# First feed-forward layer of a fused kernel: the scale moved into ScalarE's rounding copy, the shift moved behind the second product

## The chip, the cores and the metric

One core of one Trainium2 chip runs the whole program in one launch. The metric is device time in microseconds (us). The core has five instruction streams that run side by side and meet through semaphores: TensorE (PE: matmuls; PEld: its weight loads), VectorE (DVE), ScalarE (ACT), GpSimd (POOL) and SyncE (SP), which issues nearly all transfers. Each engine takes its instructions in the order in which they are written; one that waits holds all that stand behind it.

## The reference, cut to what matters

An attention stage (2 batches, 8 heads, 576 tokens, head size 64) makes x of 1152 tokens by 512. It is followed by a dense feed-forward layer, which the change touches, and by one with four weighted experts, which it doesn't:

```
h = x @ w_in                      # 1152 x 512 times 512 x 2048
r = np.maximum(h, 0.0)
g = s * (r * r) + b               # s and b are one number each
x = g @ w_out                     # 2048 x 512
...
out += p[:, e:e+1] * (np.maximum(x @ w1[e], 0.0) @ w2[e])     # four experts
```

## The kernel before, in words

All products run in float32 precision by three passes: each operand is split into a rounded part "hi" and a rest "lo", and TensorE multiplies hi by hi, hi by lo and lo by hi into one sum (`split_passes`). So each operand costs two more operations before TensorE can have it: a copy that rounds, and a subtraction.

The first layer takes the 1152 tokens in 4 tiles of 288 (`NARROW`) and the 2048 hidden features in 16 blocks of 128, which makes 64 steps (`MLP_STEPS`), n = 16 * tile + f. A step has an up product (`mlp_up`, 12 matmuls of 288 columns, line 598, into bank 4 or 5 of PSUM in turn) and a down product (`mlp_down`, 12 matmuls of 288 columns, line 619, which add to banks 0 to 3 through the 16 steps of a tile). TensorE's order is up(n), then down(n - 2), then stages of the attention that are not finished yet. Between the two products stands the elementwise work of a step:

1. ScalarE: g_full = relu(h), line 740 (`relu`).
2. VectorE: g_full = max(h, 0) * g_full, the square, line 887 (`squared`).
3. VectorE: g_full = g_full * s + b, line 890 (`affine_done`).
4. VectorE: g_hi = rounded copy of g_full, line 892 (`g_hi_done`).
5. VectorE: g_lo = g_full - g_hi, line 894 (`g_lo_done`).

up(n + 2) waits for square(n), as it writes the bank that the square reads; down(n) waits for g_lo(n). g_full and g_lo lie at one address. There are three such buffers.

At the end of a tile `finish_tile` turns banks 0 to 3 into the next layer's x: ScalarE writes the rounded part (line 747), VectorE the rest (line 901). The first down product of the next tile waits for that, bank by bank.

Weights come in chunks of 1 MB. ScalarE rounds each block of 128 x 512 (`split_hi`, line 694) two steps ahead of its use, and GpSimd subtracts (`split_lo`, line 1003). In steps 4 to 13 of the first tile VectorE does the subtraction for w_in (line 810), GpSimd that for w_out.

The attention runs in six units. Units 0 and 1 come ahead of the first layer; `whole_unit_table` puts the stages of units 2 to 5 by hand among the steps: unit 2 in the first tile (stages at steps 0 to 6), 3 and 4 in the second, 5 in the third. A unit's chain: scores (PE), maxima (DVE), exp (ACT), norm (DVE, lines 832 to 838), the same for pooled keys (exp ACT line 704, pooled norm DVE lines 852 to 858), turn (PE), turn copy (ACT line 714), pooled turn (PE line 543), its copy (ACT line 721), pooled values, values (PE), sum (DVE). "BEFORE" stages stand ahead of a step's square on VectorE (norm, pooled norm), "BEHIND" stages stand behind a step's work on each engine (maxima, exp, pooled exp, turn copy). In the first tile GpSimd has also to add up keys and values of the second batch (`pool_keys`, `pool_values`).

Behind the 64 steps come 96 steps of the experts, of 12 matmuls of 384 and 9 of 512 columns (lines 598 and 644), up to the end.

Of the kernel before, what the change touches and what calls it, by code (L numbers as in the profile page):

```python
# [8 lines left out]
F32 = mybir.dt.float32  # L9
F32R = mybir.dt.float32r  # L10
BF16 = mybir.dt.bfloat16
ALU = mybir.AluOpType
ACT = mybir.ActivationFunctionType
# [9 lines left out]
P = 128  # L23
HP = HEADS // 2
KB = D_MODEL // P
# [12 lines left out]
XB = 96  # L38
BLOCKS_PER_TILE = 3
MLP_TILES = TOKENS // (BLOCKS_PER_TILE * XB)  # L40
NARROW = BLOCKS_PER_TILE * XB
TILE = 4 * XB
TILES = TOKENS // TILE
SUB = TILE // P
F_BLOCKS = D_FF // P
# [11 lines left out]
HI, LO = 0, 1  # L57
SCALE = 1.0 / HEAD_DIM ** 0.5
MASKED = -1.0e30
DMA = 16  # L60
# [12 lines left out]
def half_count(unit, half):  # L73

    return 2 * unit + half + 1
# [67 lines left out]
def down_count(m):  # L143

    visit, f = divmod(m, E_BLOCKS)
    return MLP_STEPS + visit * (E_BLOCKS - 1 + SUB) + (f + 1 if f < E_BLOCKS - 1 else E_BLOCKS - 1 + SUB)


def o_count(n):
    return n + 1 if n < MLP_STEPS else down_count(n - MLP_STEPS)  # L150
# [22 lines left out]
def build(nc, q_d, k_d, vwin_d, vpool_d, ident_d, mask_d, win_d, wout_d, s_d, b_d, probs_d, w1_d, w2_d, out_d):  # L173
    ctx = ExitStack()
    with ctx:
        def semaphore(name):
            return ctx.enter_context(nc.semaphore(name))
# [7 lines left out]
        def region(nbytes):  # L185
            at = top[0]
            top[0] += (nbytes + 31) // 32 * 32
            assert top[0] <= nc.sbuf_top, (top[0], nc.sbuf_top)
            return at

        def tensor(name, shape, dt, at=None):
            size = int(np.prod(shape[1:])) * (2 if dt == BF16 else 4)
            at = region(size) if at is None else at
            return nc.alloc_sbuf_tensor_at(name, list(shape), dt, offset=at)
# [11 lines left out]
        x = tensor("x", x_shape, F32R, x_at)  # L206
        x_full = tensor("x_full", x_shape, F32, x_at)

        g_shapes = {3: NARROW, 2: TILE}
        g_at = region(2 * f4 * max(n * width for n, width in g_shapes.items()))  # L210
        g_hi, g_lo, g_full = {}, {}, {}
        for bufs, width in g_shapes.items():
# [4 lines left out]
            g_full[bufs] = [tensor(f"g_full{bufs}_{i}", shape, F32, at_hi[i] + f4 * width) for i in range(bufs)]  # L217
        s_col = tensor("s_col", [P, 1], F32)
        b_col = tensor("b_col", [P, 1], F32)
        probs = tensor("probs", [P, N_ROWS, EXPERTS], F32)  # L220
        prob_sum = tensor("prob_sum", [P, N_ROWS], F32)

# [40 lines left out]
        banks = ctx.enter_context(nc.psum_tensor("banks", [P, 8, 512], F32))  # L263
# [40 lines left out]
        def x_blocks(part, k, first, n):  # L304
            return x[:, first:first + n, part, k, :]
# [4 lines left out]
        def g_buffer(n):  # L310
            return (3, (n - MLP_STEPS) % 3) if n < MLP_STEPS else (2, n % 2)

        def split_passes(hi_a, lo_a, hi_b, lo_b):
# [7 lines left out]
        v_in, v1_in, sb_in, probs_in = (semaphore(n) for n in ("v_in", "v1_in", "sb_in", "probs_in"))  # L321
# [16 lines left out]
            semaphore(n) for n in ("transposed", "at_copied", "p_transposed", "p_at_copied"))  # L338
        p_out, up_copied, local_out, x_summed, x_hi_done, x_lo_done = (
            semaphore(n) for n in ("p_out", "up_copied", "local_out", "x_summed", "x_hi_done", "x_lo_done"))  # L340
        h_done, o_done, relu_done, squared, affine_done, g_hi_done, g_lo_done = (
            semaphore(n) for n in ("h_done", "o_done", "relu_done", "squared", "affine_done", "g_hi_done", "g_lo_done"))
        x2_hi_done, x2_lo_done, relu_hi_done, relu_lo_done, acc_done, probs_step = (
            semaphore(n) for n in ("x2_hi_done", "x2_lo_done", "relu_hi_done", "relu_lo_done", "acc_done", "probs_step"))
        stored = [semaphore(f"stored{row}") for row in range(N_ROWS)]
# [10 lines left out]
        def wait_weights(e, c, fb):  # L356
            e.wait_ge(w_hi_done, HI_COUNT[c, fb])
            e.wait_ge(w_lo_vector if ON_VECTOR[c, fb] else w_lo_pool, LO_COUNT[c, fb])
# [114 lines left out]
        def tensor_program(pe):  # L473
            w = Waits(pe)
# [130 lines left out]
            def mlp_down(n):  # L605
                tile, f = divmod(n, F_BLOCKS)
                c, fb = 2 * (f // CHUNK_BLOCKS) + 1, f % CHUNK_BLOCKS
                i, (bufs, gi) = c % SLOTS, g_buffer(n)
                wait_weights(w, c, fb)
                w.wait_ge(g_lo_done, n + 1)  # L610
                for d in range(KB):
                    if tile:
                        w.wait_ge(x2_lo_done, KB * (tile - 1) + d + 1)
                    elif d < 2:
                        w.wait_ge(x_summed, 4)
                    else:
                        w.wait_ge(minus_max, half_count(2, 1))
                    for j, (a, m) in enumerate(split_passes(w_hi[i], w_lo[i], g_hi[bufs][gi], g_lo[bufs][gi])):
                        done = pe.matmul(banks[:, d, 0:NARROW], a[:, fb, P * d:P * (d + 1)], m[:, 0:NARROW],  # L619
                                         start=(f == 0 and j == 0), stop=(f == F_BLOCKS - 1 and j == 2))  # L620
                done.then_inc(o_done, 1)

            def expert_up(m):
                visit, f = divmod(m, E_BLOCKS)
                e_id, tile = divmod(visit, TILES)
                up_product(MLP_STEPS + m, MLP_CHUNKS + EXPERT_CHUNKS * e_id + f // CHUNK_BLOCKS, f % CHUNK_BLOCKS,
                           TILE // XB * tile, TILE // XB)

# [59 lines left out]
        def scalar_program(act):  # L688
            w = Waits(act)
# [45 lines left out]
            def relu(n):  # L735
                bufs, i = g_buffer(n)
                w.wait_ge(h_done, n + 1)
                if n >= bufs:
                    w.wait_ge(o_done, o_count(n - bufs))
                act.activation(g_full[bufs][i][:, 0:NARROW], banks[:, 4 + n % 2, 0:NARROW],  # L740
                               ACT.Relu).then_inc(relu_done, 1)

            def finish_tile(tile):
                for d in range(KB):
                    src = banks[:, d, 0:NARROW].rearrange("p (b t) -> p b t", t=XB)
                    w.wait_ge(o_done, o_count(F_BLOCKS * (tile + 1) - 1))
                    act.activation(x_blocks(HI, d, BLOCKS_PER_TILE * tile, BLOCKS_PER_TILE), src,
                                   ACT.Copy).then_inc(x2_hi_done, 1)

            def relu_high(m):  # L750
                bufs, i = g_buffer(MLP_STEPS + m)
                w.wait_ge(h_done, MLP_STEPS + m + 1)
                w.wait_ge(o_done, o_count(MLP_STEPS + m - bufs))
                act.activation(g_hi[bufs][i][:, :], banks[:, 4 + m % 2, 0:TILE], ACT.Relu).then_inc(relu_hi_done, 1)  # L754

# [48 lines left out]
        def vector_program(dve):  # L804
            w = Waits(dve)
# [76 lines left out]
            def squared_relu(n):  # L882
                h = banks[:, 4 + n % 2, 0:NARROW]
                bufs, i = g_buffer(n)
                full, hi, lo = (t[bufs][i][:, 0:NARROW] for t in (g_full, g_hi, g_lo))
                w.wait_ge(relu_done, n + 1)
                dve.scalar_tensor_tensor(full, h, 0.0, full, ALU.max, ALU.mult).then_inc(squared, 1)  # L887
                w.wait_ge(squared, n + 1)
                w.wait_ge(sb_in, 2 * DMA)
                dve.tensor_scalar(full, full, s_col[:, :], b_col[:, :], ALU.mult, ALU.add).then_inc(affine_done, 1)  # L890
                w.wait_ge(affine_done, n + 1)
                dve.tensor_copy(hi, full).then_inc(g_hi_done, 1)  # L892
                w.wait_ge(g_hi_done, n + 1)
                dve.tensor_tensor(lo, full, hi.bitcast(F32), ALU.subtract).then_inc(g_lo_done, 1)  # L894

            def finish_tile(tile):
                for d in range(KB):
                    src = banks[:, d, 0:NARROW].rearrange("p (b t) -> p b t", t=XB)
                    first = BLOCKS_PER_TILE * tile
                    w.wait_ge(x2_hi_done, KB * tile + d + 1)  # L900
                    dve.tensor_tensor(x_blocks(LO, d, first, BLOCKS_PER_TILE), src,
                                      x_blocks(HI, d, first, BLOCKS_PER_TILE).bitcast(F32),
                                      ALU.subtract).then_inc(x2_lo_done, 1)

            def relu_low(m):
                bufs, i = g_buffer(MLP_STEPS + m)
                w.wait_ge(relu_hi_done, m + 1)
                dve.scalar_tensor_tensor(g_lo[bufs][i][:, :], banks[:, 4 + m % 2, 0:TILE], 0.0,  # L908
                                         g_hi[bufs][i][:, :].bitcast(F32), ALU.max,
# [87 lines left out]
        def gpsimd_program(pool):  # L997
            w = Waits(pool)
# [14 lines left out]
            def pool_keys(b):  # L1013
                own = HP // 2 if b == 0 else HP
                src = k_all[b][:, 0:own, REACH:REACH + SEQ].rearrange("p h (s t) -> p t h s", t=FACTOR)
                if b == 0:
                    w.wait_ge(k0_first_in, DMA)
                    w.wait_ge(k0_rest_in, DMA)
                else:
                    w.wait_ge(k1_all_in, DMA)  # L1020
                    w.wait_ge(p_scores_done, UNITS_PER_BATCH)
                sum_of_four([src[:, t] for t in range(FACTOR)], k_pool[:, 0:own, :], pooled_k, 3 * b)
# [19 lines left out]

            pool.memset(work0["a_loc"][:, :, :, :], 0.0).then_inc(zero_a, 1)
            pool.memset(work1["a_loc"][:, :, :, :], 0.0).then_inc(zero_a, 1)
            pool_keys(0)
            pool_queries(1)
            pool_values(0, 0)
# [22 lines left out]
        @block.scalar  # L1070
        def _(e):
            scalar_program(e)
# [63 lines left out]
```

## Time and profile before

| | |
|---|---|
| time, median of 3 runs | 716.02 us (715.71 to 716.03) |
| time of the profiled execution | 715.22 us |
| span of the profiled execution, first to last instruction | 713.4 us |
| busy share of the span: PE, DVE, ACT, POOL | 97%, 42%, 22%, 22% |
| mean granted clock of TensorE, of full speed | 0.973 |

The profile is one execution. The span leaves out 1.8 us of that execution's time around the first and the last instruction. Matmuls are pipelined and their ends are modelled: one of 288 columns is shown with some 295 ns, while such matmuls start 132 ns apart. An idle time in brackets stands ahead of an instruction, with what ended it.

### The profile page before, as it was taken

The page shows a single profiled execution, that of the slowest core. Times are in us where ns is not written, and L with a number is a line of the kernel's source. Part 1 is how long each engine was busy: PE and PEld are TensorE (multiplying, and loading weights), DVE is VectorE, ACT ScalarE, POOL GpSimd, SP SyncE. Part 2 cuts the span into 40 slices and gives each one's busy share as a digit, 9 for nine tenths or more (in the row PEclk, how much of TensorE's full clock was granted, in tenths as well). Part 3 has the DMA queues.
Part 4 walks back from the last instruction along what each step waited for, and adds up shares of the span by engine and source line. Part 5 has one row for each costly group of instructions (what it writes and reads, how often), then busy time and mean ns, then how long its engine had stood idle before and what let it go on. Part 6 is the DMA issues. An engine that isn't in the chain of part 4 may idle for free.

```text
span 713.4 us, 10396 instructions
## 1 busy us (share of the span) xinstructions
PE 689.3 (97%) x4476; PEld 645.5 (90%) x4476; DVE 300.3 (42%) x548; ACT 156.4 (22%) x319; POOL 154.4 (22%) x125
## 2 busy tenths in 40 slices
PE   5897979999999999999999999999999999999998
PEld 5787979999999999999999999999999999999997
DVE  6949996847576557931212212121212121212122
ACT  1334421212222122422222112221122221111110
POOL 4657470101000002622222002331013220000000
PEclk9669999999999999999999999999999999999999
DMA  9965110101000014530001320003300000001011
GB/s 229 260 214 170 34 53 1 47 27 46 26 1 2 1 45 134 178 118 1 0 1 60 118 60 1 1 0 119 119 0 1 1 1 0 1 1 44 1 45 45
DMA packets 19506, 39.31 MB, mean 55 GB/s; under 512 B 1532, under 2 KB 4188, under 8 KB 19044
## 3 DMA queue, kind: packets, MB, share of 16 engines
q1 hardware_dynamic: 19236, 38.52, 17.8%
q8 instruction: 35, 0.57, 0.3%
q10 hardware_dynamic: 224, 0.12, 0.1%
q14 instruction: 11, 0.09, 0.0%
HBM read 36.28 MB, written 2.36 MB: 54 GB/s over the span
## 4 chain that ended last, share of the span: by engine, by line
PE 88%; DVE 8%; DMA 1%; issue 1%; ACT 1%; SPq 0%; DVEq 0%
PE banks L598 42%; PE banks L644 28%; PE banks L619 13%; PE banks L499 2%; DMA k_all<-k_dram 1%; DVE g_lo L894 1%; DVE g_hi L892 1%; PE banks L555 1%; DVE g_full L890 1%; PE banks L575 1%; DVE w_lo L810 1%; DVE a_loc L838 1%; PE banks L517 1%; DVE a_pool L858 1%; DVE a_loc L824 1%
## 5 line engine op out<-in xcount | busy, mean ns | idle before, releaser
L598 PE MATMUL banks<-x,w_hi 128*128 128x384 f32 (+1 forms) x1280 | 308.5, 327 | 1.4 <-DVE g_full L887 1.4
L598 PEld LDWEIGHTS banks<-x,w_hi 128*128 128x128 f32 x1280 | 226.7, 192 | 9.9 <-issue 1.6
L598 PE MATMUL banks<-x,w_lo 128*128 128x384 f32 (+1 forms) x640 | 208.3, 325 | 0.0
L1003 POOL TENSOR_TENSOR w_lo<-w_raw,w_hi 128x512 fp32r<-128x512 f32 x86 | 113.2, 1322 | 367.6 <-ACT w_hi L694 367.6
L908 DVE SCALAR_TENSOR_TENSOR g_lo<-banks,g_hi 128x384 fp32r<-128x384 f32 x96 | 53.6, 558 | 324.2 <-ACT g_hi L754 324.2
L598 PEld LDWEIGHTS banks<-x,w_lo 128*128 128x128 f32 x640 | 122.3, 191 | 0.0
L754 ACT ACTIVATE g_hi<-banks 128x384 fp32r<-128x384 f32 x96 | 47.2, 492 | 327.8 <-PE banks L598 322.9
L644 PE MATMUL banks<-w_lo,g_hi 128*128 128x512 f32 x288 | 114.0, 396 | 0.0
L644 PE MATMUL banks<-w_hi,g_hi 128*128 128x512 f32 x288 | 113.7, 395 | 0.0
L644 PE MATMUL banks<-w_hi,g_lo 128*128 128x512 f32 x288 | 111.8, 388 | 0.0
L619 PE MATMUL banks<-g_hi,w_hi 128*128 128x288 f32 x256 | 76.5, 299 | 5.7 <-DVE g_lo L894 5.7
L619 PE MATMUL banks<-g_lo,w_hi 128*128 128x288 f32 x256 | 77.1, 301 | 0.0
L619 PE MATMUL banks<-g_hi,w_lo 128*128 128x288 f32 x256 | 76.5, 299 | 0.0
L644 PEld LDWEIGHTS banks<-w_hi,g_lo 128*128 128x128 f32 x288 | 54.1, 188 | 12.9
L644 PEld LDWEIGHTS banks<-w_hi,g_hi 128*128 128x128 f32 x288 | 54.0, 188 | 9.1
L644 PEld LDWEIGHTS banks<-w_lo,g_hi 128*128 128x128 f32 x288 | 54.0, 187 | 7.6
L694 ACT ACTIVATE w_hi<-w_raw 128x512 fp32r<-128x512 f32 x96 | 57.8, 623 | 1.0 <-DMA w_raw<-w_out_dram 1.0
L740 ACT ACTIVATE g_full<-banks 128x288 f32<-128x288 f32 x64 | 26.3, 412 | 130.4 <-PE banks L598 130.1
L619 PEld LDWEIGHTS banks<-g_hi,w_hi 128*128 128x128 f32 x256 | 49.0, 191 | 6.3 <-DVE g_lo L894 2.9
L619 PEld LDWEIGHTS banks<-g_lo,w_hi 128*128 128x128 f32 x256 | 48.8, 191 | 0.0
L619 PEld LDWEIGHTS banks<-g_hi,w_lo 128*128 128x128 f32 x256 | 48.7, 190 | 0.0
L887 DVE SCALAR_TENSOR_TENSOR g_full<-banks,g_full 128x288 f32<-128x288 f32 x64 | 29.0, 453 | 40.7 <-ACT g_full L740 40.6
(66 smaller groups left out, 450.1 us busy)
## 6 DMA issues: line engine op xcount, KB each, us to landing
w_raw<-w_dram SPq DMA_DIRECT2D x16, 1024.0 KB, 5.2
w_raw<-w_in_dram SPq DMA_DIRECT2D x4, 1024.0 KB, 15.4
w_raw<-w_out_dram SPq DMA_DIRECT2D x4, 1024.0 KB, 16.4
v_buf<-vwin_dram SPq DMA_DIRECT2D x12, 216.0 KB
q_buf<-q_dram SPq DMA_DIRECT2D x12, 192.0 KB, 5.3
v_raw<-vpool_dram SPq DMA_DIRECT2D x4, 576.0 KB
out_dram<-acc SPq DMA_DIRECT2D x9, 256.0 KB, 2.1
k_buf<-k_dram SPq DMA_DIRECT2D x3, 396.0 KB, 4.4
```

The costliest lines, as they stand in the source:

```text
L499: done = pe.matmul(s_loc[:, half, 2 * h + r, :], q[:, :, :, win, h].rearrange("p a q -> p (a q)"), k[:, h, k_off + WIN * win:k_off + WIN * ...
L517: done = pe.matmul(s_pool[:, h // 2, h % 2, :], q_pool[:, :, :, h].rearrange("p s w -> p (s w)"), k_pool[:, h, :], start=True, stop=True, ...
L555: done = pe.matmul(o_view[64 * par:64 * par + 64, h, :], v_pool[:, c, P * h + 64 * par:P * h + 64 * par + 64], at_pool[:, HP * c + h, WIN ...
L598: done = pe.matmul(h, a[:, k, cols], m, start=(k == 0 and j == 0), stop=(k == KB - 1 and j == 2))
L619: done = pe.matmul(banks[:, d, 0:NARROW], a[:, fb, P * d:P * (d + 1)], m[:, 0:NARROW], start=(f == 0 and j == 0), stop=(f == F_BLOCKS - 1 ...
L644: done = pe.matmul(banks[:, bank, :], a[:, P * r:P * (r + 1)], mv[:, fb, :], start=(f == 0 and j == 0), stop=(f == E_BLOCKS - 1 and j == 2))
L694: act.activation(block_of(w_hi[i], c, fb), block_of(w_raw[i], c, fb), ACT.Copy).then_inc(w_hi_done, 1)
L740: act.activation(g_full[bufs][i][:, 0:NARROW], banks[:, 4 + n % 2, 0:NARROW], ACT.Relu).then_inc(relu_done, 1)
L754: act.activation(g_hi[bufs][i][:, :], banks[:, 4 + m % 2, 0:TILE], ACT.Relu).then_inc(relu_hi_done, 1)
L887: dve.scalar_tensor_tensor(full, h, 0.0, full, ALU.max, ALU.mult).then_inc(squared, 1)
L908: dve.scalar_tensor_tensor(g_lo[bufs][i][:, :], banks[:, 4 + m % 2, 0:TILE], 0.0, g_hi[bufs][i][:, :].bitcast(F32), ALU.max, ALU.subtract) ...
L1003: pool.tensor_tensor(block_of(w_lo[i], c, fb), block_of(w_raw[i], c, fb), block_of(w_hi[i], c, fb).bitcast(F32), ALU.subtract).then_inc(w_ ...
```

## The change

- g loses b: g' = s * r * r. The rounded part comes from ScalarE now, as a copy of the square with `scale=s_col`; it waits for VectorE's square (`squared`) and stands in ScalarE's stream right behind that step's relu, ahead of the step's BEHIND stages.
- g_lo = g_full * s - g_hi in one operation of VectorE (scalar_tensor_tensor on two operands in SBUF). Lines 890 and 892 go.
- b times the sums of w_out's rows is what is missing from the down product then. Three memsets for each of the three buffers, on GpSimd, put a column of ones behind g_hi's 288 columns, zero columns beside it and behind g_lo's; in the first tile the down product runs over 290 columns (`WIDE`), so column 288 of banks 0 to 3 holds the sums. The memsets stand behind the two of a_loc, ahead of the first `pool_keys`. TensorE waits for them once (`ones_set`).
- At the end of the first tile VectorE makes b_term = b * column 288 (4 values a partition); each tile's finish adds it: ScalarE by an Identity with a bias in place of a Copy, VectorE by a scalar_tensor_tensor in place of the subtraction.
- Each g buffer is 8 columns wider.

```diff
@@ tensors
-        g_shapes = {3: NARROW, 2: TILE}
+        g_shapes = {3: NARROW + 8, 2: TILE}
+        b_term = tensor("b_term", [P, KB], F32)
@@ TensorE, mlp_down
                 w.wait_ge(g_lo_done, n + 1)
+                w.wait_ge(ones_set, 9)
+                width = NARROW if tile else WIDE
...
-                        done = pe.matmul(banks[:, d, 0:NARROW], a[:, fb, P * d:P * (d + 1)], m[:, 0:NARROW],
+                        done = pe.matmul(banks[:, d, 0:width], a[:, fb, P * d:P * (d + 1)], m[:, 0:width],
@@ ScalarE, relu
                                ACT.Relu).then_inc(relu_done, 1)
+                w.wait_ge(squared, n + 1)
+                w.wait_ge(sb_in, 2 * DMA)
+                act.activation(g_hi[bufs][i][:, 0:NARROW], g_full[bufs][i][:, 0:NARROW], ACT.Copy,
+                               scale=s_col[:, :]).then_inc(g_hi_done, 1)
@@ ScalarE, finish_tile
                     w.wait_ge(o_done, o_count(F_BLOCKS * (tile + 1) - 1))
-                    act.activation(x_blocks(HI, d, BLOCKS_PER_TILE * tile, BLOCKS_PER_TILE), src,
-                                   ACT.Copy).then_inc(x2_hi_done, 1)
+                    w.wait_ge(b_term_done, 1)
+                    act.activation(x_blocks(HI, d, BLOCKS_PER_TILE * tile, BLOCKS_PER_TILE), src, ACT.Identity,
+                                   bias=b_term[:, d:d + 1]).then_inc(x2_hi_done, 1)
@@ VectorE, squared_relu
                 dve.scalar_tensor_tensor(full, h, 0.0, full, ALU.max, ALU.mult).then_inc(squared, 1)
-                w.wait_ge(squared, n + 1)
-                w.wait_ge(sb_in, 2 * DMA)
-                dve.tensor_scalar(full, full, s_col[:, :], b_col[:, :], ALU.mult, ALU.add).then_inc(affine_done, 1)
-                w.wait_ge(affine_done, n + 1)
-                dve.tensor_copy(hi, full).then_inc(g_hi_done, 1)
                 w.wait_ge(g_hi_done, n + 1)
-                dve.tensor_tensor(lo, full, hi.bitcast(F32), ALU.subtract).then_inc(g_lo_done, 1)
+                dve.scalar_tensor_tensor(lo, full, s_col[:, :], hi.bitcast(F32), ALU.mult,
+                                         ALU.subtract).then_inc(g_lo_done, 1)
@@ VectorE, finish_tile
+                if tile == 0:
+                    w.wait_ge(o_done, o_count(F_BLOCKS - 1))
+                    w.wait_ge(sb_in, 2 * DMA)
+                    dve.tensor_scalar(b_term[:, :], banks[:, 0:KB, NARROW:NARROW + 1].rearrange("p d o -> p (d o)"),
+                                      b_col[:, :], None, ALU.mult).then_inc(b_term_done, 1)
+                    w.wait_ge(b_term_done, 1)
...
-                    dve.tensor_tensor(x_blocks(LO, d, first, BLOCKS_PER_TILE), src,
-                                      x_blocks(HI, d, first, BLOCKS_PER_TILE).bitcast(F32),
-                                      ALU.subtract).then_inc(x2_lo_done, 1)
+                    dve.scalar_tensor_tensor(lo, src.rearrange("p (b t) -> p b t", t=XB), b_term[:, d:d + 1],
+                                             hi.bitcast(F32), ALU.add, ALU.subtract).then_inc(x2_lo_done, 1)
@@ GpSimd, behind the memsets of a_loc
+            for i in range(3):
+                pool.memset(g_lo[3][i][:, NARROW:WIDE].bitcast(F32), 0.0).then_inc(ones_set, 1)
+                pool.memset(g_hi[3][i][:, NARROW + 1:WIDE].bitcast(F32), 0.0).then_inc(ones_set, 1)
+                pool.memset(g_hi[3][i][:, NARROW:NARROW + 1].bitcast(F32), 1.0).then_inc(ones_set, 1)
```

## Rows read from the trace of the kernel before

**Rows 1.** The page, its line of busy time by engine: us, share, instructions.

```profile
PE 689.3 (97%) x4476; PEld 645.5 (90%) x4476; DVE 300.3 (42%) x548; ACT 156.4 (22%) x319; POOL 154.4 (22%) x125
```

**Rows 2.** Stretches of the span: us, each engine's busy us (instructions), then granted clock.

```profile
60.00:100.00 40.00, 32.32 (x305) 30.59 (x304) 37.79 (x51) 15.31 (x31) 27.35 (x19) 0.96 0.21 54
120.00:160.00 40.00, 40.00 (x356) 39.51 (x356) 24.98 (x54) 8.71 (x19) 3.03 (x3) 0.95 0.11 33
```

**Rows 3.** TensorE's waits from 59 to 125 us: us in total, times, longest.

```profile
PE banks L619 <- DVE g_lo L894: 5.7, 3, 2.7
PE banks L598 <- DVE g_full L887: 1.4, 1, 1.4
PE banks L543 <- DVE a_pool L858: 0.7, 1, 0.7
```

**Rows 4.** The chain that ended last, in order of time: start us, us, what.

```profile
70.26 2.98 PE banks L619 x12
73.24 1.44 PE banks L555 x32
...
78.13 1.12 PE banks L575 x64
...
100.35 1.83 PE banks L598 x12
...
110.18 1.59 PE banks L598 x12
...
119.96 2.50 PE banks L499 x16
...
303.69 2.12 PE banks L598 x12
```

**Rows 5.** Timeline of VectorE: start, us, line, operation.

```profile
88.51 0.92 DVE L890 TENSOR_SCALAR g_full<-g_full,s_col,b_col 128x288 f32<-128x288 f32 x1
89.46 1.27 DVE L892 CAST g_hi<-g_full 128x288 fp32r<-128x288 f32 x1
90.77 1.41 DVE L894 TENSOR_TENSOR g_lo<-g_full,g_hi 128x288 fp32r<-128x288 f32 x1
...
96.83 3.01 DVE L810 TENSOR_TENSOR w_lo<-w_raw,w_hi 128x512 fp32r<-128x512 f32 x1
...
110.99 0.45 DVE L887 SCALAR_TENSOR_TENSOR g_full<-banks,g_full 128x288 f32<-128x288 f32 x1
...
112.66 0.45 DVE L887 SCALAR_TENSOR_TENSOR g_full<-banks,g_full 128x288 f32<-128x288 f32 x1
```

**Rows 6.** Timeline of GpSimd, at the start and in the dense stretch.

```profile
11.96 0.83 POOL L1008 TENSOR_TENSOR k_pool<-k_all 128x288 f32<-128x288 f32 x1 [9.38 <-DMA k_all<-k_dram]
...
87.52 4.34 POOL L1003 TENSOR_TENSOR w_lo<-w_raw,w_hi 128x512 fp32r<-128x512 f32 x3
```

**Rows 7.** Groups of ScalarE's instructions from 47 to 311 us: busy us, mean ns.

```profile
L740 ACT ACTIVATE g_full<-banks 128x288 f32<-128x288 f32 x64 | 26.3, 412 | 130.4 <-PE banks L598 130.1
L694 ACT ACTIVATE w_hi<-w_raw 128x512 fp32r<-128x512 f32 x40 | 23.2, 623 | 0.0
```

**Rows 8.** Timeline of VectorE and ScalarE: attention unit 2 in the first tile.

```profile
58.33 1.83 DVE L838 TENSOR_TENSOR a_loc<-a_loc,stat_loc 96x864 f32<-96x864 f32 x1
...
63.40 1.60 DVE L858 TENSOR_TENSOR a_pool<-a_pool,stat_pool 96x576 f32<-96x576 f32 x1
...
56.67 0.69 ACT L704 ACTIVATE a_pool<-a_pool 96x576 f32<-96x576 f32 x1 [0.79 <-DVE a_pool L847]
...
61.18 0.81 ACT L714 ACTIVATE at<-banks 128x768 f32<-128x768 f32 x1 [2.31 <-PE banks L529]
```

**Rows 9.** Timeline of VectorE and TensorE: attention unit 3 in the second tile.

```profile
132.85 1.04 DVE L832 TENSOR_REDUCE stat_loc<-a_loc 96x16 f32<-96x864 f32 x1
...
139.01 0.75 DVE L858 TENSOR_TENSOR a_pool<-a_pool,stat_pool 96x576 f32<-96x576 f32 x1
...
141.48 0.82 PE L543 MATMUL banks<-ident,a_pool 96*72 96x96 f32 x8
```

More of the change, by code:

```diff
@@ L41 @@
 NARROW = BLOCKS_PER_TILE * XB
+WIDE = NARROW + 2
 TILE = 4 * XB
@@ L340, in build @@
             semaphore(n) for n in ("p_out", "up_copied", "local_out", "x_summed", "x_hi_done", "x_lo_done"))
-        h_done, o_done, relu_done, squared, affine_done, g_hi_done, g_lo_done = (
-            semaphore(n) for n in ("h_done", "o_done", "relu_done", "squared", "affine_done", "g_hi_done", "g_lo_done"))
+        h_done, o_done, relu_done, squared, g_hi_done, g_lo_done, ones_set, b_term_done = (
+            semaphore(n) for n in ("h_done", "o_done", "relu_done", "squared", "g_hi_done", "g_lo_done", "ones_set",
+                                   "b_term_done"))
         x2_hi_done, x2_lo_done, relu_hi_done, relu_lo_done, acc_done, probs_step = (
@@ L887, in squared_relu @@
                 dve.scalar_tensor_tensor(full, h, 0.0, full, ALU.max, ALU.mult).then_inc(squared, 1)
-                w.wait_ge(squared, n + 1)
-                w.wait_ge(sb_in, 2 * DMA)
-                dve.tensor_scalar(full, full, s_col[:, :], b_col[:, :], ALU.mult, ALU.add).then_inc(affine_done, 1)
-                w.wait_ge(affine_done, n + 1)
-                dve.tensor_copy(hi, full).then_inc(g_hi_done, 1)
                 w.wait_ge(g_hi_done, n + 1)
-                dve.tensor_tensor(lo, full, hi.bitcast(F32), ALU.subtract).then_inc(g_lo_done, 1)
+                dve.scalar_tensor_tensor(lo, full, s_col[:, :], hi.bitcast(F32), ALU.mult,
+                                         ALU.subtract).then_inc(g_lo_done, 1)
             def finish_tile(tile):
+                if tile == 0:
[4 more added lines that the diff above has]
+                    w.wait_ge(b_term_done, 1)
                 for d in range(KB):
-                    src = banks[:, d, 0:NARROW].rearrange("p (b t) -> p b t", t=XB)
+                    src = banks[:, d, 0:NARROW]
                     first = BLOCKS_PER_TILE * tile
+                    lo, hi = (x_blocks(part, d, first, BLOCKS_PER_TILE) for part in (LO, HI))
                     w.wait_ge(x2_hi_done, KB * tile + d + 1)
-                    dve.tensor_tensor(x_blocks(LO, d, first, BLOCKS_PER_TILE), src,
-                                      x_blocks(HI, d, first, BLOCKS_PER_TILE).bitcast(F32),
-                                      ALU.subtract).then_inc(x2_lo_done, 1)
+                    dve.scalar_tensor_tensor(lo, src.rearrange("p (b t) -> p b t", t=XB), b_term[:, d:d + 1],
+                                             hi.bitcast(F32), ALU.add, ALU.subtract).then_inc(x2_lo_done, 1)
             def relu_low(m):
```

## Prediction

> **What bounds the kernel now.** The page comes first: TensorE is busy 97% of the span, VectorE 42% [rows 1]. By these averages less work for VectorE would be worth nothing. The second view, busy time by stretches, says where that is not so: from 120 us on TensorE is busy without a break, and from 60 to 100 us it is busy 32.3 of 40 us while VectorE is busy 37.8 [rows 2]. So only the first tile of the first layer is bound by VectorE; the gain can come from there alone, and whatever stops TensorE later is a loss in full.
>
> The third view, TensorE's waits between 59 and 125 us, names what it waits for there: g_lo three times (5.7 us), a square (1.4), pooled norm (0.7); 7.8 us in all [rows 3]. The fourth, the chain, adds what a wait costs behind it. Twelve matmuls of 288 columns take 1.59 us. Behind the 2.7 us wait the same twelve took 2.98, at half of the granted clock; behind the 1.44 us wait they took 1.83, a pipeline that has to fill [rows 4].
>
> The fifth, VectorE beside GpSimd, tells why VectorE is late. With GpSimd still, a step's four operations repeat every 1.67 us (110.99 to 112.66), half of TensorE's 3.2 us (two groups of 1.59) [rows 4, 5]. While GpSimd runs three operations of 1.45 us from 87.52 on [rows 6], lines 890, 892 and 894 take 0.92, 1.27 and 1.41 us and end at 89.43, 90.73 and 92.18, each 0.3 to 0.5 behind the end of one of GpSimd's operations (88.97, 90.42, 91.86) [rows 5, 6]. So each of these three waits for whatever GpSimd runs, and runs then; line 887, with one operand in PSUM, stays at 0.45 [rows 5]. Line 810 behaves like the three.
>
> **The change, part by part.** *Removed from VectorE:* lines 890 and 892, two of the four operations of a step that can meet GpSimd. In a dense step that is 0.92 + 1.27 = 2.2 us [rows 5].
>
> *Added to ScalarE:* 64 copies of 288 columns. The trace has no copy of that form; between line 740's 0.41 (288 columns from PSUM) and line 694's 0.62 (512 from SBUF) [rows 7] I take 0.45, as 288 is the first one's size. VectorE waits meanwhile, and does not get all of the removed time back: square 0.48, copy 0.48, lo 0.38 make 1.34 a quiet step, 0.33 less than 1.67 and no more. The new lo has two operands in SBUF; no row shows it. Its ends are 0.45 (line 887) and 1.41 (line 894 beside GpSimd) [rows 5]; I take 0.46 alone and the wait for GpSimd's operation when there is one, as it reads what line 894 reads.
>
> The Trainium skill, "SBUF — State Buffer", section "Who interferes with whom", says that a VectorE operation with two inputs in SBUF contends with a GpSimd operation that reads SBUF, and that copies and tensor_scalar may take the same pair of ports: the ends of lines 890 to 894 behind GpSimd's operations agree [rows 5, 6], and by that rule the new lo keeps its wait too; without that wait the squares would come sooner and the sum would stay.
>
> *Moved on ScalarE:* the copy holds its stream until the square is done. Behind it stand the step's BEHIND stages and the next step's weight roundings and relu. I replayed the first tile with these durations. Unit 2 first: norm(2) ended at 60.16 (its last operation, 58.33 + 1.83, beside GpSimd) [rows 8]; it ends near 59.2, as steps 0 and 1 are 0.33 shorter each and that operation meets less of GpSimd's work. Square(2) 59.65, copy(2) 60.1. Pooled exp now stands behind that copy: it ran at 56.67 and now runs from 60.1 for 0.69; pooled norm follows, some 1.1 for its first three operations and 1.60 for its last, and ends at 63.5, where it ended at 65.0 [rows 8]. Square(3) 63.95, copy(3) 64.4, and only then the turn copy, 0.81 long, which ran at 61.18 [rows 8]: 65.25. Pooled turn waits for it and starts at 65.3, where it started behind pooled norm at 65.0 with a wait of 0.7 [rows 3, 8]. TensorE is ready 0.2 earlier, since turn(2) is: so the wait is 1.2.
>
> Then TensorE's wish against VectorE's supply. Up(8) to up(15) would start at 78.4, 81.6, 84.8, 88.0, 91.2, 94.4, 97.6 and 100.8 (1.6 a group; pooled turn 0.8, pooled values 1.44, values 1.12 [rows 4, 9] and a refill in between). Squares 6 to 13, which they need, end at 75.4, 80.0, 84.1, 88.1, 90.5, 93.0, 97.1 and 101.0: a step from square to square is copy 0.48, two weight roundings of 0.62, relu 0.41 [rows 7] and square 0.48, which is 2.6, or with GpSimd running square 0.48, copy 0.48, lo 1.4 and line 810 1.7, which is 4.0. It has 0.2 us of waits left.
>
> Sum in the first tile: waits 7.8, the slow group 2.98 - 1.59 = 1.4, four refills of 1.83 - 1.59 = 0.24 make 10.2 to be had. Less the new wait at pooled turn, 1.2 + 0.24, and the 0.2 left: 8.6; plus 0.1 for turn(2), which waited too: **8.7 us gained.**
>
> *Columns:* 16 x 12 matmuls by two more. Groups of 384 columns take 2.12, of 288 1.59 [rows 4], so 0.46 ns a column: 192 x 2 x 0.46 = **0.2 us lost**. The ends are nothing and the full price of 384, 44 ns x 192 = 8.5; 290 is next to 288.
>
> *Units 3 to 5:* there TensorE has no wait to give back. The same chain in unit 3: norm from 132.85 to pooled norm's end at 139.01 + 0.75 = 139.76 [rows 9] had one step's four operations in it, 1.67; now it has square 0.48, copy 0.48 and the pooled exp that comes behind, 0.69, the same 1.65. Then square 0.48, copy 0.48 and turn copy 0.81 end at 141.5. Pooled turn started at 141.48 [rows 9]. There is no slack; I take units 4 and 5 for alike. I take **0.2 us lost**, from 0 to 1.
>
> ScalarE's page in the Trainium skill, "ScalarE: Activation LUTs", section "What ACT_TABLE_LOAD costs", gives 186 + 0.833 N ns and 93 more for a pointer operand: an estimate of 0.52 us for this copy. No run here shows it; by it two copies in the chain of units 3 and 4 add 0.3 us, and the time would be 708.0.
>
> *At nothing:* nine memsets of one or two columns: even at the 0.83 us of GpSimd's addition of 288 columns they are 7.5 and fit into its idle 9.38 before 11.96 [rows 6]. The b_term operation (under 0.45, by line 887) and the first finish: unit 3's scores, groups of 2.5 us from 119.96 [rows 4], lie between down(15) and down(16). The later finishes keep their operations; at the third TensorE has up(50), 1.59, as cover, and 0.1 more in each of four Identities would eat most of it. Without the cover each is lost once, under 0.5 us. The wider buffers move nothing that is read in another way.
>
> Total: 8.7 - 0.2 - 0.2 = 8.3. From the profiled execution's own 715.22 that is 706.9; the median of the runs stands 0.8 above it (716.02), so **707.7 us**. About 0.2% (1.4 us) is what a measurement of this kernel can tell from no change.
>
> **Rivals.**
> *A, VectorE stays late beside GpSimd.* The remaining two, lo and line 810, still wait; at 96.83 one of line 810 took 3.01 [rows 5], past more than one of GpSimd's operations. If lo does so too, a dense step is 0.48 + 0.48 + 1.4 + 3.0 = 5.4 and the waits behind 80 us stay: 5.7 + 1.4 - 2.7 = 4.4 and three refills, 5.1. Gain 3.2: 712.8; in part, about 710. Against it: GpSimd also gets its operations done sooner with fewer to contend with.
> *B, nothing measurable.* The 290 columns cost as much as 384: 8.5 - 0.2 more, 716.0. Against it: times go with columns in the rows.
> *C, slower: ScalarE held.* In units 3, 4 and 5 the turn copy comes late, and TensorE, busy all through [rows 2], stops. The price, by the one long wait in the trace, is 2.7 + 1.4 of clock a unit [rows 3, 4], 12.3 for three: 720.0. It decides from 8.3 / 3 = 2.8 us a unit. For it: no slack at 141.48. Against: the chain has only two copies, so each would have to be over 1 us late.
> The Trainium skill's "ScalarE: Activation LUTs", "Rules for kernel authors", would leave a multiplication on VectorE; it speaks for C, and no run here shows yet what the moved copy takes.
>
> **How the numbers follow.** Forecast 0.68 (705.5 to 709.5), A 0.19, B 0.05, C 0.08. The low end is the whole 10.2 without new waits but the columns (706.0), less 0.5 for the replay's rounding; the high end takes in nearly all of A: 705.5 to 712.5, which holds 0.68 x 0.92 + 0.19 x 0.9, 0.8. Faster 0.87, same 0.05, slower 0.08.
>
> **What would show it.** Right: TensorE's waits on g_lo and the square between 60 and 101 us nearly gone, no group near 2.98 us there; one wait of about 1.2 us at pooled turn, ended by ScalarE's turn copy; VectorE with two operations a step, lo long only beside GpSimd; up(15) nine us earlier; the rest shifted and not longer. Wrong: waits on g_lo left near 90 (A); groups of line 619 in the first tile well over 1.6 us (B); TensorE idle before line 543 in the second and third tile by more than 0.3 us (C).

## The result and the profile after

| | before | after |
|---|---|---|
| median, same chip | 715.87 us (4 runs, 714.75 to 716.03) | 708.83 us (4 runs, 708.43 to 709.23) |
| ratio | | 0.9905, interval 0.9888 to 0.9922 |
| profiled execution: time, span, clock | 715.22, 713.4, 0.973 | 709.05, 707.2, 0.980 |

Faster by 7.0 us, where 8.3 was forecast; the time forecast, 707.7 us, is 1.1 below the one measured, whose runs all lie in the range given; as a ratio it is 707.7 / 716.02 = 0.9884, just outside the interval. On a second chip (below) the same kernel gained 5.0 us: its own time was alike there, that of before 1.6 lower.

The page of the changed kernel, first part: busy time, share of the span, instructions of each engine.

```profile
PE 686.8 (97%) x4476; PEld 643.2 (91%) x4476; DVE 244.5 (35%) x421; ACT 188.9 (27%) x383; POOL 154.1 (22%) x134
```

VectorE lost 127 operations and 56 us of busy time, ScalarE took 32 us on [rows 1], and TensorE's busy time hardly moved. The same, by stretches (PE, PEld, DVE, ACT, POOL busy, then granted clock, share of DMA, GB/s):

```profile
60.00:100.00 40.00, 36.92 (x356) 36.06 (x354) 32.53 (x41) 22.95 (x49) 28.50 (x20) 1.00 0.17 45
...
120.00:160.00 40.00, 40.00 (x352) 39.41 (x351) 19.73 (x36) 12.34 (x24) 3.04 (x3) 0.92 0.19 52
```

Between 60 and 100 us TensorE is busy for 36.9 us, up from 32.3, and VectorE for 32.5, down from 37.8 [rows 2]. From 120 to 600 us TensorE is still never idle, and no wait of it shows behind 120. What it still waits for between 45 and 130 us (total, times, longest):

```profile
PE banks L547 <- ACT at L720: 2.3, 1, 2.3
PE banks L602 <- DVE g_full L898: 2.1, 2, 1.3
```

The waits on g_lo are gone. There were 7.8 us of waits [rows 3], there are 4.4: one on the turn copy at pooled turn, two on squares (0.78 ahead of up(11) and 1.28 ahead of up(13)). The chain of waits of the changed kernel, from the first up product to the scores of unit 3:

```profile
43.05 3.01 PE banks L602 x12
...
64.87 0.79 ACT at L720
...
99.28 3.90 DVE w_lo L821
103.18 0.38 DVE g_full L898
...
103.70 1.83 PE banks L602 x12
...
114.08 2.50 PE banks L503 x16
```

And one line of the chain before, its first up product:

```profile
44.34 2.79 PE banks L598 x12
```

This gives a length that the runs below are compared by: from up(0), at 43.05, to unit 3's scores, at 114.08, is 71.0 us. Before, up(0) stood at 44.34 and those scores at 119.96 [rows 4]: 75.6. So by this length the first tile gave 4.6 us. From there to the end of the span it is 593.1 us, and was 713.4 - 119.96 = 593.4. The rest of the 6.2 us between the two spans is an up(0) that came 1.3 us sooner; on that see the last experiments.

Both ends of this need care, because the granted clock differs between profiles. Behind up(0) TensorE was busy without a break in both, but at half clock for longer in the changed kernel. Two stretches, the first of the kernel before, the second of the changed one:

```profile
47.13:52.24 5.11, 5.11 (x63) 5.06 (x63) 3.90 (x9) 1.98 (x4) 2.41 (x3) 1.00 0.20 67
...
43.05:47.62 4.57, 4.57 (x47) 4.13 (x48) 0.48 (x2) 1.62 (x4) 4.17 (x4) 0.50 0.63 200
```

So from up(0) to the pooled scores of unit 2, which stand behind up(1), it took 7.7 us before and 8.6 in the changed kernel, and of the 1.3 us of sooner start 0.5 are left there:

```profile
52.06 1.56 PE L517 MATMUL banks<-k_pool,q_pool 128*96 128x144 f32 x8
...
51.60 1.56 PE L521 MATMUL banks<-k_pool,q_pool 128*96 128x144 f32 x8
```

The *inner length*, from these pooled scores to unit 3's scores, leaves that stretch out: 119.96 - 52.06 = 67.9 us before, 114.08 - 51.60 = 62.5 in the changed kernel. By it the first tile gave 5.4 us. The end behind unit 3's scores takes 590.6 to 594.5 us over all profiles shown here. In a second profile of the changed kernel it is 591.0, and the first up product behind the scores takes 1.65 us there at full clock, where it takes 2.74 at a granted clock of 0.53 in this one. So a change of 0.3 us in that end can't be told from none.

VectorE in the changed kernel, some of its operations in order (start, us, instruction; in brackets the idle time ahead):

```profile
60.32 0.75 DVE L863 TENSOR_REDUCE stat_pool<-a_pool 96x4 f32<-96x576 f32 x1
61.10 1.09 DVE L865 TENSOR_SCALAR stat_pool<-stat_pool 96x4 f32<-96x4 f32 x1
62.23 0.18 DVE L867 RECIPROCAL stat_pool<-stat_pool 96x4 f32<-96x4 f32 x1
62.44 1.59 DVE L869 TENSOR_TENSOR a_pool<-a_pool,stat_pool 96x576 f32<-96x576 f32 x1
...
85.30 0.52 DVE L900 SCALAR_TENSOR_TENSOR g_lo<-g_full,s_col,g_hi 128x288 fp32r<-128x288 f32 x1 [0.61 <-ACT g_hi L750]
85.81 2.95 DVE L821 TENSOR_TENSOR w_lo<-w_raw,w_hi 128x512 fp32r<-128x512 f32 x1
...
90.26 0.69 DVE L821 TENSOR_TENSOR w_lo<-w_raw,w_hi 128x512 fp32r<-128x512 f32 x1
...
94.53 1.56 DVE L900 SCALAR_TENSOR_TENSOR g_lo<-g_full,s_col,g_hi 128x288 fp32r<-128x288 f32 x1 [0.61 <-ACT g_hi L750]
...
99.28 3.90 DVE L821 TENSOR_TENSOR w_lo<-w_raw,w_hi 128x512 fp32r<-128x512 f32 x1
103.11 0.45 DVE L898 SCALAR_TENSOR_TENSOR g_full<-banks,g_full 128x288 f32<-128x288 f32 x1
```

GpSimd in the same stretch (L1017 is its share of the weights, L1022 and L1025 the additions of keys, values and queries):

```profile
60.88 2.54 POOL L1017 TENSOR_TENSOR w_lo<-w_raw,w_hi 128x512 fp32r<-128x512 f32 x2 [3.66 <-ACT w_hi L700]
...
82.39 3.08 POOL L1025 TENSOR_TENSOR v_pool<-v_pool,v_raw 72x512 f32<-72x512 f32 x2
85.43 2.78 POOL L1017 TENSOR_TENSOR w_lo<-w_raw,w_hi 128x512 fp32r<-128x512 f32 x2
...
98.91 2.78 POOL L1017 TENSOR_TENSOR w_lo<-w_raw,w_hi 128x512 fp32r<-128x512 f32 x2
101.64 0.99 POOL L1022 TENSOR_TENSOR q_pool<-q_buf 128x384 f32<-128x384 f32 x1
```

Line 821 takes 0.69 us when it runs alone (90.26). Started at 85.81 it takes 2.95 and ends 0.5 us behind the second of two GpSimd operations (88.21); started at 99.28 it takes 3.90 and ends 0.55 behind the third that stood there (102.63). So a VectorE operation that meets GpSimd need not only wait for the running one: the next ones can get in ahead of it as well. The square behind it is late, and with it up(13).

The other wait, on ScalarE and TensorE. ScalarE between 59 and 66 us:

```profile
59.17 0.54 ACT L750 ACTIVATE g_hi<-g_full,s_col 128x288 fp32r<-128x288 f32 x1 [3.75 <-DVE g_full L898]
59.61 0.67 ACT L710 ACTIVATE a_pool<-a_pool 96x576 f32<-96x576 f32 x1
...
64.43 0.53 ACT L750 ACTIVATE g_hi<-g_full,s_col 128x288 fp32r<-128x288 f32 x1 [2.81 <-DVE g_full L898]
64.87 0.79 ACT L720 ACTIVATE at<-banks 128x768 f32<-128x768 f32 x1
```

TensorE, at the pooled turn of unit 2 and at that of unit 3:

```profile
65.81 0.83 PE L547 MATMUL banks<-ident,a_pool 96*72 96x96 f32 x8 [2.31 <-ACT at L720]
...
135.39 0.29 PE L625 MATMUL banks<-g_hi,w_lo 128*128 128x288 f32 x1
135.63 0.82 PE L547 MATMUL banks<-ident,a_pool 96*72 96x96 f32 x8
```

In unit 2 the copy at 64.43 stands idle for 2.81 us until VectorE has done pooled norm (to 64.03) and the square; the turn copy, which needs neither, stands behind it, and TensorE stands for 2.31 us. In unit 3 there is no such gap; in the chain pooled turn takes 0.77 us there and 0.75 in unit 4, where it took 0.66 before.

### The profile page after: what moved, and what is told of

Its sections match the earlier page's. It is cut to its first block, busy times and chain, and to the rows that moved or that the text cites. A ratio compares the mean times of both kernels' runs of the same rounds, so it can differ in the third digit from the quotient of the medians.

```text
span 707.2 us, 10346 instructions
## 1 busy us (share of the span) xinstructions
PE 686.8 (97%) x4476; PEld 643.2 (91%) x4476; DVE 244.5 (35%) x421; ACT 188.9 (27%) x383; POOL 154.1 (22%) x134
## 4 chain that ended last, share of the span: by engine, by line
PE 88%; DVE 5%; DMA 3%; ACT 2%; SPq 1%; issue 1%; ACTq 0%
PE banks L602 42%; PE banks L650 28%; PE banks L625 12%; DMA w_raw<-w_out_dram 3%; PE banks L503 3%; DVE w_lo L821 2%; DVE g_lo L900 1%; PE banks L521 1%; PE banks L579 1%; PE banks L559 1%; ACT w_hi L700 1%; DVE g_full L898 1%; ACT g_hi L750 1%; PE banks L547 1%; SPq L378 0%
## 5 line engine op out<-in xcount | busy, mean ns | idle before, releaser
L1017 POOL TENSOR_TENSOR w_lo<-w_raw,w_hi 128x512 fp32r<-128x512 f32 x86 | 111.5, 1303 | 365.0 <-ACT w_hi L700 365.0
L625 PE MATMUL banks<-g_hi,w_hi 128*128 128x288 f32 (+1 forms) x256 | 76.2, 298 | 0.1
L625 PE MATMUL banks<-g_lo,w_hi 128*128 128x288 f32 (+1 forms) x256 | 76.0, 297 | 0.0
L625 PE MATMUL banks<-g_hi,w_lo 128*128 128x288 f32 (+1 forms) x256 | 75.6, 295 | 0.0
L750 ACT ACTIVATE g_hi<-g_full,s_col 128x288 fp32r<-128x288 f32 x64 | 34.3, 536 | 64.7 <-DVE g_full L898 64.7
L900 DVE SCALAR_TENSOR_TENSOR g_lo<-g_full,s_col,g_hi 128x288 fp32r<-128x288 f32 x64 | 37.7, 589 | 38.7 <-ACT g_hi L750 38.7
```

Of the source, the lines that this page charges most:

```text
L625: done = pe.matmul(banks[:, d, 0:width], a[:, fb, P * d:P * (d + 1)], m[:, 0:width], start=(f == 0 and j == 0), stop=(f == F_BLOCKS - 1 an ...
L750: act.activation(g_hi[bufs][i][:, 0:NARROW], g_full[bufs][i][:, 0:NARROW], ACT.Copy, scale=s_col[:, :]).then_inc(g_hi_done, 1)
L900: dve.scalar_tensor_tensor(lo, full, s_col[:, :], hi.bitcast(F32), ALU.mult, ALU.subtract).then_inc(g_lo_done, 1)
L1017: pool.tensor_tensor(block_of(w_lo[i], c, fb), block_of(w_raw[i], c, fb), block_of(w_hi[i], c, fb).bitcast(F32), ALU.subtract).then_inc(w_ ...
```

## The experiments

All compare with the kernel before on the same chip: 714.18 us for the first four, 714.22 for the next three, 714.17 for the last two. The length of the first tile is taken as above, from up(0) (before 75.6, changed 71.0) and as the inner length (before 67.9, changed 62.5).

**The turn copy ahead of the rounding copy.**

```
+            def round_high(n):     # the rounding copy, cut out of relu(n)
...
                 relu(n)
-                for stage, unit in BEHIND_RELU.get(at, []):
-                    if stage in stages:
+                behind = [(stage, unit) for stage, unit in BEHIND_RELU.get(at, []) if stage in stages]
+                for stage, unit in behind:
+                    if stage == "turn":
+                        stages[stage](unit)
+                round_high(n)
+                for stage, unit in behind:
+                    if stage != "turn":
                         stages[stage](unit)
```

> The changed kernel with one thing moved: ScalarE does unit's turn copy ahead of the step's rounding copy, not behind it. Theory (ScalarE is held at the rounding copy, and VectorE beside GpSimd is the limit behind it): TensorE's wait of 2.3 us at pooled turn of unit 2 falls to about 0.5, which is pooled norm's end, but the squares that up(11) and up(13) wait for come only some 0.7 earlier, as their steps are set by VectorE's two operations beside GpSimd; so the waits on the square grow from 2.1 to about 3 and the time falls by 0.7 to 708.1. Rival 1 (the held turn copy alone is what is missing): all of 1.8 comes back, 707.0. Rival 2 (the wait at pooled turn costs nothing, since TensorE would wait later anyway): 708.8, unchanged.

705.92 us, ratio 0.9885 (0.9870 to 0.9900). Its waits between 45 and 125 us:

```profile
PE banks L602 <- DVE g_full L906: 2.5, 3, 1.3
PE banks L547 <- DVE a_pool L877: 0.6, 1, 0.6
```

The wait on the turn copy is gone; behind it pooled norm is late, with 0.6 (line 877 is 869 of the changed kernel). First tile 43.45 to 113.71, 70.3; inner length 61.7. So 0.8 of the 2.3 us came back in length: pooled norm was the next to be late, and the waits on squares grew from 2.1 us in two to 2.5 in three, as expected. On the whole time this run can't be told from the change by their ratios, whose intervals overlap.

**GpSimd's values of the second batch later**, out of the steps in which VectorE subtracts weights.

```
-    behind.setdefault((0, 7), []).append(("values 0", 1))
-    behind.setdefault((0, 11), []).append(("values 1", 1))
+    behind.setdefault((0, 14), []).append(("values 0", 1))
     stand(3, 1, 0)
+    behind.setdefault((1, 0), []).append(("values 1", 1))
```

> The changed kernel with GpSimd's six additions of the second batch's values moved from steps 7 and 11 of the first tile to the end of that tile and the start of the second. Theory (VectorE's operations wait for GpSimd's): line 821 of 2.95 and 3.90 us near 86 and 99 fall to 0.7 to 1.8, the waits on the square at up(11) and up(13), 0.8 and 1.3 us with a refill of 0.24 each, vanish: 2.5 less, 706.3. The wait of 2.3 at pooled turn stays. Rival (GpSimd's own weight subtractions are enough to hold VectorE): waits on the square stay over 1.5 us in all, time over 708.

705.53 us, ratio 0.9874 (0.9857 to 0.9891). The only wait left between 45 and 125 us:

```profile
PE banks L547 <- ACT at L720: 2.7, 1, 2.7
```

And line 821 between 60 and 101 us (busy, mean ns), which was 17.1 us and 1,713 ns for the same ten operations in the changed kernel:

```profile
L821 DVE TENSOR_TENSOR w_lo<-w_raw,w_hi 128x512 fp32r<-128x512 f32 x10 | 9.5, 952 | 0.7 <-ACT w_hi L700 0.7
```

The same VectorE instructions, in the same order, and no wait on a square: what made them late was GpSimd. First tile 43.78 to 112.80, 69.0; inner length 61.5. This length hides part of what the move gives: behind the wait of 2.7 the granted clock was 0.57 from 65.87 to 69.88 us, and the up product there took 2.83 us; in the changed kernel it was 1.00 from 65.81 to 70.00.

**Both moves.**

> Both moves of the two runs beside it: turn copy ahead of the rounding copy, and GpSimd's additions of values later. Theory: with VectorE no longer late, the 1.8 us of the held turn copy come back in full, and the 2.5 too: 704.5, TensorE's waits between up(2) and the end of the first tile under 1 us. Rival: the two do not add up, time at 706 or above.

703.29 us, ratio 0.9843 (0.9828 to 0.9858), the lowest ratio of the study. First tile 43.34 to 109.15, 65.8; inner length 58.3. That is 4.2 less than the changed kernel, more than the 0.8 and the 1.0 of the single moves: alone, each left or lengthened the other's wait. One wait is left:

```profile
PE banks L547 <- DVE a_pool L877: 0.9, 1, 0.9
```

**The rounding copy, with s, on VectorE.** b still behind the second product; VectorE has three operations a step and ScalarE is never held.

```
-                w.wait_ge(squared, n + 1)                    # ScalarE
...
-                act.activation(g_hi[...], g_full[...], ACT.Copy, scale=s_col[:, :]).then_inc(g_hi_done, 1)
...
+                w.wait_ge(squared, n + 1)                    # VectorE
...
+                dve.tensor_scalar(hi, full, s_col[:, :], None, ALU.mult).then_inc(g_hi_done, 1)
```

> The changed kernel with the rounding copy back on VectorE: hi = rounded s * square as a tensor_scalar, so three operations a step where the change has two and the kernel before had four; ScalarE is never held; b stays behind the product. Theory (what is gained is operations that meet GpSimd's): a dense step is square 0.5, hi 1.3, lo 1.4 and the weight subtraction 1.7, 4.9 us, against 5.8 before and 4.0 with the change; the gain is about half, 712. No wait on ScalarE's turn copy at pooled turn. Rival (ScalarE's hold costs more than the third operation): 708.5 or less.

707.59 us, ratio 0.9911 (0.9895 to 0.9927). The waits between 45 and 125 us, and then a dense step on VectorE:

```profile
PE banks L625 <- DVE g_lo L899: 2.5, 5, 0.7
PE banks L602 <- DVE g_full L894: 0.6, 3, 0.2
```

```profile
89.72 0.44 DVE L894 SCALAR_TENSOR_TENSOR g_full<-banks,g_full 128x288 f32<-128x288 f32 x1
90.20 0.90 DVE L897 TENSOR_SCALAR g_hi<-g_full,s_col 128x288 fp32r<-128x288 f32 x1
91.13 1.42 DVE L899 SCALAR_TENSOR_TENSOR g_lo<-g_full,s_col,g_hi 128x288 fp32r<-128x288 f32 x1
92.47 1.78 DVE L817 TENSOR_TENSOR w_lo<-w_raw,w_hi 128x512 fp32r<-128x512 f32 x1
94.17 0.45 DVE L894 SCALAR_TENSOR_TENSOR g_full<-banks,g_full 128x288 f32<-128x288 f32 x1
```

Not the 712 expected: the step is 94.17 - 89.72 = 4.45 us, pooled turn doesn't wait, and the time can't be told from that of the change. First tile 44.58 to 116.45, 71.9; of these 1.4 are up(1), 3.0 us for twelve matmuls where the changed kernel has 1.66: the granted clock from 52 to 54 us was 0.50 in this execution, at half speed. The inner length, behind that, is 62.6, as good as the changed kernel's 62.5. What handing s to ScalarE saves on VectorE, the hold at pooled turn takes again: where the turn copy stands in front, with the copy still on ScalarE, the runs on the same chip take 705.63 to 706.74 us, here 706.83 to 709.02.

**The change once more**, on another chip.

> The changed kernel once more, with more rounds, beside the next two on one chip. All theories: 0.9905 of the kernel before, within 0.0017; its trace shows again the wait for the turn copy at pooled turn, 2.3 us, and the waits for the square at up(11) and up(13), 0.8 and 1.3 us, within half a microsecond.

709.20 us, ratio 0.9932 (0.9919 to 0.9945), somewhat less gain than in the first comparison, and just outside the 0.9888 to 0.9922 that was expected; the two intervals still overlap. Its profile shows the same two waits, 2.3 and 2.1, and a first tile of 42.40 to 113.40, 71.0, with an inner length of 62.4.

**The kernel before, with only the values later.**

> The kernel before, without the change, with GpSimd's six additions of the second batch's values moved to the end of the first tile and the start of the second. Theory (what VectorE loses is the wait for GpSimd's operations, and the change helps by having fewer operations that wait): the waits behind 80 us, 1.74, 1.26 and 1.44, fall to under 1.5 in all; the 2.7 us wait near 70 us, which stands beside the additions of keys, stays; gain about 3.5 us or 0.995. Rival (VectorE has too many operations with or without GpSimd's values): waits behind 80 us over 3 us, 0.999.

710.77 us, ratio 0.9949 (0.9936 to 0.9963). The waits between 45 and 130 us, to be set against 7.8:

```profile
PE banks L619 <- DVE g_lo L894: 3.6, 2, 2.0
PE banks L598 <- DVE g_full L887: 0.2, 1, 0.2
```

Nothing of the change is in it, VectorE has all its four operations, and half of the gain or more is there (3.6 us by the ratio, against 7.0 and 5.0); first tile 44.19 to 116.60, 72.4. In the inner length it is more, 4.0 of 5.4 (63.9). The wait of 2.03 that is left at 68.91 stands beside GpSimd's additions of keys, which were not moved.

**Rounding on VectorE and the values later.**

> The rounding copy with s on VectorE (three operations a step, ScalarE never held), b behind the product, and GpSimd's additions of values later. Theory (beside less of GpSimd's work VectorE's three operations fit into TensorE's step, and ScalarE's part buys nothing): as fast as the run with both moves, 0.984 to 0.986 of before, TensorE's waits in the first tile under 1.5 us. Rival (the third operation still meets GpSimd's weight subtractions and its additions of keys): waits of 3 us or more, 0.989.

704.55 us, ratio 0.9859 (0.9845 to 0.9872), first tile 43.68 to 110.39, 66.7; inner length 58.4. One wait is left between 45 and 125 us:

```profile
PE banks L625 <- DVE g_lo L899: 0.5, 1, 0.5
```

With GpSimd out of the way the third operation on VectorE costs next to nothing: inner length 58.4 here, 58.3 with the copy on ScalarE and the turn copy ahead of it; ratio 0.9859 here, 0.9843 there, on two chips and with intervals that overlap.

**Nine spare memsets in the kernel before**, for the sooner start of up(0).

```
...
             pool.memset(work1["a_loc"][:, :, :, :], 0.0).then_inc(zero_a, 1)
+            for i in range(9):
+                pool.memset(spare[:, 2 * i:2 * i + 1 + i % 2], 0.0).then_inc(spare_set, 1)
             pool_keys(0)
```

> The kernel before with nine memsets of one or two columns on a spare tensor on GpSimd, at the place of the change's nine. In the profiles so far the first up product starts at 42.2 to 43.6 us in the kernels with the change's memsets and ScalarE copy and at 43.5 to 44.4 in the others. Theory (that start moves with the first transfers, not with the edit; memsets hide in GpSimd's idle time): 1.000 of before, start anywhere from 42 to 44.4. Rival (the memsets shift GpSimd's first additions and so bring the start about 1.2 us forward): 0.998, start below 43.

714.24 us, ratio 0.9999 (0.9984 to 1.0015). GpSimd at its start:

```profile
2.51 0.37 POOL L1048 MEMSET spare<- 128x1 f32 x9
11.59 0.83 POOL L1010 TENSOR_TENSOR k_pool<-k_all 128x288 f32<-128x288 f32 x1 [8.71 <-DMA k_all<-k_dram]
```

The memsets take 0.37 us and hide in GpSimd's wait for the first keys. up(0) stood at 43.64 here, and the inner length is 67.6. Over all profiles up(0) stood between 42.4 and 44.6, in changed and unchanged kernels (42.40 and 43.05 for the same changed one), so the 1.3 us of sooner start are not shown to be the change's.

**Both moves, and all of the first tile's weight subtractions on GpSimd.**

```
...
-        vector = 4 <= f - 2 < F_BLOCKS
+        vector = False
```

> The run with both moves, and besides all of the first tile's weight subtractions on GpSimd, so that line 821's ten operations leave VectorE. Theory (VectorE is no longer the limit once both moves are made; GpSimd then has two subtractions of 1.3 us a step and the keys' additions, some 31.5 us in steps 4 to 13 of 32 us, and starts late): TensorE waits for GpSimd's weight parts after the keys, 2 to 4 us in all; 0.987 to 0.991. Rival (VectorE's weight subtractions are still what costs): at or below 0.984.

Ratio 0.9882 (0.9861 to 0.9902), from executions of 705.28, 705.53 and 707.48 us; two others took 944 and 1,673 us, and the profile is of the last, so no rows are shown. By these three it is slower than both moves without it (0.9843, on another chip; the intervals just miss each other): VectorE's share of the subtractions pays although it meets GpSimd. That TensorE waits for GpSimd's parts then was only argued.

## Why it came out so

**Bound and place: right.** What of the gain the profiles can place is in the first tile (5.4 of 6.2 us between the two spans, by the inner length), and what bounded it was VectorE beside GpSimd. The runs show it from both sides. By their ratios, of some 714.2 us: GpSimd's values moved in the unchanged kernel gave 0.0051 or 3.6 us; one operation less on VectorE (b moved, s within the rounding copy there) gave 0.0089 or 6.4; the two together gave 0.0141 or 10.1, about their sum. The inner lengths say the same: 4.0, 5.3 and 9.5 us less than before.

**Removed operations: right in kind.** The dense step lost two of the operations that meet GpSimd. But removing one of them would have done: with the copy on VectorE the time is the same. The part that pays is b, whose move lets one operation round and scale; s on ScalarE is worth nothing that these runs can tell in the kernel as it was changed, nor once GpSimd's values are moved. Only with the turn copy in front, and the values left, is it worth something: 0.9 us of the inner length (61.7 against 62.6).

**The new wait at pooled turn: mis-sized, 2.3 us against 1.2.** The mechanism was the one forecast, as the run with the turn copy in front shows. The forecast counts from the trace before, so both are taken from unit 2's pooled scores (52.06 there, 51.60 in the changed kernel). Pooled exp was forecast at 60.1 - 52.06 = 8.0 and came at 59.61 - 51.60 = 8.0: the replay was right so far. Pooled norm was to take 2.7 us from exp's end and took 3.7 (60.32 to 64.03), since its first three operations took 2.1 us where 1.1 had been taken: line 865, on 96 x 4 elements, took 1.09 beside GpSimd's operation from 60.88, and 0.17 alone. So pooled turn came 1.0 later than forecast (65.3 - 52.06 = 13.2, but 65.81 - 51.60 = 14.2), with TensorE ready 0.1 sooner than forecast, hence 2.3. The term that was mis-sized is pooled norm beside GpSimd.

**"It has 0.2 us of waits left": wrong, 2.1.** This is the other step that failed, and the larger one. The replay of the dense steps gave line 810's successor 1.7 us, one GpSimd operation long. Here and there it had to let two or three pass: 2.95 and 3.90. The prediction had seen one such row (3.01 at 96.83 [rows 5]) and used it for rival A alone. So A came true in part: its price was 5.1 us for waits behind 80 us, and 2.1 plus two refills of 0.24, 2.6, were paid. lo itself never let more than one pass (0.52 alone, at most 1.73 beside GpSimd).

**The sum for the first tile.** 8.7 less 0.2 for the columns was forecast; 5.4 came by the inner length. The pooled turn has 1.1 of what is missing, the squares 1.9 and two more refills 0.5: 3.5, 0.4 more than the 3.1 that are missing, and these 0.4 were not traced. The time came nearer to the forecast than the tile did, and that is luck: 0.5 us came ahead of the pooled scores and 0.3 behind the tile, where 0.2 had been taken as a loss, and neither is shown to be the change's. Units 3 and 4 did lose the 0.2 that was taken, at their pooled turns (0.77 and 0.75 against 0.66).

**The rounding copy: 0.45 us was short.** In the changed kernel's groups of ScalarE and TensorE (busy, mean ns) stand

```profile
L750 ACT ACTIVATE g_hi<-g_full,s_col 128x288 fp32r<-128x288 f32 x64 | 34.3, 536 | 64.7 <-DVE g_full L898 64.7
...
L758 ACT ACTIVATE x<-banks,b_term 128x288 fp32r<-128x288 f32 x16 | 6.7, 502 | 11.3 <-PE banks L625 7.7 <-DVE b_term L908 3.6
```

```profile
L625 PE MATMUL banks<-g_hi,w_hi 128*128 128x290 f32 x63 | 18.8, 298 | 0.1
```

so 0.536, near the longer of the two prices. The estimate of 0.52 us by the Trainium skill, "ScalarE: Activation LUTs", section "What ACT_TABLE_LOAD costs", was the better one: the trace agrees with it within 4%. ScalarE's 64.7 us of idle time ahead of the copies is the hold that rival C spoke of; it made TensorE wait at one place for 2.3 us and at two for 0.1.

**Rivals B and C: out.** A matmul of 290 columns shows 298 ns, as those of 288 do in the same stretch (296 and 302 by form), and groups of line 625 in the first tile take 1.60 to 1.62 us when nothing holds them. TensorE has no wait from 120 us on that its rows show, and unit 3's pooled turn follows its down product within 0.1 us. The b_term operation and the memsets were hidden.

## What to carry to other kernels

Where the rows show one engine's operations ending only behind another's, look for the stretch where both are busy, and try to move the other engine's work out of it before the late engine's own work is cut: two moved calls gave half or more of what the rewritten layer gave, and both together more than either. When an operation that must wait goes into an engine's stream, list what stands behind it and put what is ready, and awaited, in front. Where a trace shows one row of an operation losing several turns, the sum should hold that row for some share of its instances, not only the usual one. And where single profiles are compared, the granted clock at both ends of the length comes first: here it moved a length by 0.8 us that a later marker does not show.

## What the runs showed that was not expected

A VectorE operation can lose to GpSimd two or three times in a row: line 821 took 2.95 and 3.90 us, ending 0.5 us behind the last of the operations that passed it, and 0.69 alone. The Trainium skill, "SBUF — State Buffer", section "Who interferes with whom", says that the pair of ports that VectorE shares with GpSimd is an exclusive lock; the rows agree, and show beyond it that the one that waits need not be the next.

A small size is no protection: VectorE's operation on 96 x 4 elements (line 865) took 1.09 us beside GpSimd in unit 2, and 0.17 in unit 3, with GpSimd still. It goes by the operation: the reciprocal of the same elements (line 867) took 0.18 at 62.23, while GpSimd ran (60.88 to 63.42).

```profile
132.68 0.17 DVE L865 TENSOR_SCALAR stat_pool<-stat_pool 96x4 f32<-96x4 f32 x1
```
